# Moving steps between slots in a fused attention and mixture kernel, with fewer idle turns at the start

### Which function is being tuned?

```python
# B=8, H=8, S=576, D=64; DM=512
p_packed = sm_attn(p, k, v)               # p: 32 rows per head
x = sm_attn(q, p_packed, p_packed)        # -> (B, S, 512)

x_prev = shift(x, 1)
xk = mu_k * x + (1 - mu_k) * x_prev
xr = mu_r * x + (1 - mu_r) * x_prev
k = relu(xk @ w_k)                        # 512 x 1024
v = k * k @ w_v                           # 1024 x 512
x = sigmoid(xr @ w_r) * v

u = x + (x.T @ U @ V).T                   # U: 576 x 32, V: 32 x 576
out = u + relu(u @ w_ch1) @ w_ch2         # 512 x 2048, 2048 x 512
```

### Which lines change?

Four of the eight early pieces of each middle group go one or two slots later. The attention's `pp` of the second batch goes from slot 7 to 8, and one `outA` from 34 to 35. `mix` and `split` of `xr` for the second chunk leave slot 16 of the first one for slots 2 and 4 of the second; for the first chunk of the next group, the split of `xr` leaves slot 14 and comes at slot 3 of that group. 20 of 104 and 20 of 24 idle turns go. In phase two each split stands ahead of a tile sum, and the four sums of the last unit are spread over four products instead of two. The ten loads of v that stood ahead of an early piece are put four before and six behind it. ScalarE's scaling signals each of its four tiles instead of each two.

```diff
--- before.py
+++ after.py
@@ -69,7 +69,7 @@
 NG, NU = 2, 4
 NPROD = 7
 PIECES = 2 * 2 * NG * NU
-EARLY, FIRST_AT, EARLY_AT = 20, (23, 31, 38, 43), (1, 6, 11, 15, 21, 26, 31, 36)
+EARLY, FIRST_AT, EARLY_AT = 20, (23, 31, 38, 43), (1, 6, 11, 15, 22, 28, 32, 37)
 SLOTS_P = 3
 RW, RH = 11, 3
 MIX_AT = (9, 10, 12, 14)
@@ -77,7 +77,7 @@
 WEIGHTS_AFTER = {"pp": 4, "sm1": 2}
 
 
-IDLE_TURNS = {"first": 24, (0, "scores2"): 104, "k1": 24}
+IDLE_TURNS = {"first": 24, (0, "scores2"): 84, "k1": 4}
 
 
 FIRST, MIDDLE, LAST = range(3)
@@ -99,7 +99,7 @@
 
 
     if kind == FIRST:
-        third = batch_slots(15, 17, 20, 22, 23, 24, 25, 26, 28, 29, 31, 34, 36)
+        third = batch_slots(15, 17, 20, 22, 23, 24, 25, 26, 28, 29, 31, 35, 36)
         fourth = batch_slots(37, 38, 40, 42, 43, 44, 45, 46, 47, 49, 50, 53, 55)
     else:
         third = batch_slots(6, 8, 11, 13, 15, 16, 17, 19, 21, 23, 25, 28, 30)
@@ -107,7 +107,7 @@
     here = (3, {at: steps for at, steps in fourth.items() if at < CHUNKS * NSLOT})
     rest = (1, {at - CHUNKS * NSLOT: steps for at, steps in fourth.items() if at >= CHUNKS * NSLOT})
     if kind == FIRST:
-        second = {0: ("scores1",), 2: ("a",), 4: ("pv", "qA"), 5: ("qB",), 7: ("pp",), 9: ("scores2",),
+        second = {0: ("scores1",), 2: ("a",), 4: ("pv", "qA"), 5: ("qB",), 8: ("pp",), 9: ("scores2",),
                   10: ("sm1", "norm0"), 11: ("norm1",), 13: ("outA",), 14: ("outB",)}
         return [(1, second), (2, third), here]
     return [rest, (2, third), here] if kind == MIDDLE else [rest]
@@ -160,10 +160,14 @@
             items.append(("g", 3 * c, int(c == 2), 0))
         if not last_chunk:
 
-            at0 = (15, 15, 16, 16) if kind == FIRST and c == 0 else MIX_AT
+            at0 = (15, 15) if kind == FIRST and c == 0 else MIX_AT if c < 2 else MIX_AT[:3]
             for where, one in zip(at0, (("mix", 0), ("split", 0), ("mix", 1), ("split", 1))):
                 if at == where:
                     items.append(one + (c + 1,))
+        if kind == FIRST and c == 1 and at in (2, 4):
+            items.append(("mix" if at == 2 else "split", 1, 1))
+        if kind != FIRST and c == 0 and at == 3:
+            items.append(("split", 1, 0))
         if kind == FIRST and c == 0 and at in (1, 3):
             items.append(("mix" if at == 1 else "split", 1, 0))
         if kind == FIRST and c == 0 and at in (2, 4):
@@ -300,10 +304,10 @@
             items.append(("m2", g, pos, i))
             if g == 0 and e in TURN_AT and turns:
                 items += turns.pop(0)
-            if e < 2:
-                items += [("t", g, NU - 1, 2 * e), ("t", g, NU - 1, 2 * e + 1)]
             if e + RH < NPROD * NU:
                 items.append(("split", g, e + RH))
+            if e < NU:
+                items.append(("t", g, NU - 1, e))
             if ready:
                 items += ready.pop(0)
             if i == NU - 1 and pos == R11:
@@ -815,7 +819,7 @@
             h = int(step == "outB")
             dve.wait_ge(L.out_ps, 2 * n + h + 1)
             if mixes is not None:
-                dve.wait_ge(scaled_prev, mixes)
+                dve.wait_ge(scaled_prev, 2 * mixes)
             nc.vector.tensor_copy(x_cols(slot, 0, h), halves(L.reg[0])).then_inc(L.x_dve, 1)
 
     def segments(c, ft, shift):
@@ -844,15 +848,15 @@
                 last = nc.scalar.activation(mixed[:, ft, :].rearrange("p (a n) -> p a n", a=2),
                                             segments(c, ft, 1), ACT.Copy,
                                             scale=one_minus_mu[:, which, ft:ft + 1])
-            last.then_inc(scaled_prev, 1)
+                last.then_inc(scaled_prev, 1)
 
     def dve_mix(dve, C, c, which, batches, sides=(0, 1)):
 
         m = 2 * C + which
         x_ready(dve, batches)
         for side_ in sides:
-            dve.wait_ge(scaled_prev, 2 * m + side_ + 1)
             for ft in (2 * side_, 2 * side_ + 1):
+                dve.wait_ge(scaled_prev, CT * m + ft + 1)
                 out3 = mixed[:, ft, :].rearrange("p (a n) -> p a n", a=2)
                 last = nc.vector.scalar_tensor_tensor(out3, segments(c, ft, 0), mu[:, which, ft:ft + 1], out3,
                                                       ALU.mult, ALU.add)
@@ -1452,9 +1456,9 @@
             src = p[n, hp:H:2, :, 32 * dh:32 * dh + 32].rearrange("c n d -> n c d")
             eng.dma_start(att.pz[32 * quad:32 * quad + 32, :, :], src).then_inc(att.p_in, 16)
 
-    def load_v(eng, n, done):
+    def load_v(eng, n, done, part=range(VLOADS)):
         ge(eng, att.pv_ps, n)
-        for h in range(VLOADS):
+        for h in part:
             if h < H:
                 src = v[n, h, 0:1, :]
                 rows = bass.AP(src.tensor, src.offset, [[(TT - 1) * D, 4], [KB * D, 32], [1, (TT - 1) * D]])
@@ -1588,7 +1592,7 @@
 
                 sp.wait_ge(att.x_act, 2 * B)
                 sp.wait_ge(att.x_dve, 2 * B)
-                sp.wait_ge(scaled_prev, 4 * NCH)
+                sp.wait_ge(scaled_prev, 2 * CT * NCH)
                 sp.wait_ge(mix_ok, 4 * NCH)
                 pieces_stored(sp)
                 load_x2(0, 0)
@@ -1709,8 +1713,8 @@
                 early_piece(early_no(g, k))
                 if k == 2:
                     scale_p(2 * g + 3)
-                if k == 3:
-                    load_v(pool, 2 * g + 3, att.v_in)
+                if k in (3, 4):
+                    load_v(pool, 2 * g + 3, att.v_in, range(4) if k == 3 else range(4, VLOADS))
             if 2 * g + 4 < B:
                 load_v(pool, 2 * g + 4, att.v_in)
                 scale_p(2 * g + 4)
```

### What did one profiled run look like?

One profiled execution on the slowest core, in us unless ns is written; L12 is line 12 of the kernel. 1 busy time (PEld: TensorE's weight loads), 2 busy tenths in 40 slices (PEclk: granted clock), 3 DMA queues, 4 the chain that ended last, 5 costly groups with the idle time before them and its releaser, 6 DMA issues.

```text
span 1354.4 us, 21458 instructions
## 1 busy us (share of the span) xinstructions
PE 1317.4 (97%) x7666; PEld 1134.1 (84%) x7666; DVE 955.6 (71%) x1557; ACT 700.7 (52%) x1233; POOL 227.9 (17%) x328
## 2 busy tenths in 40 slices
PE   8899999989999999999999999999999999999997
PEld 7878787868887888888999999888888888888886
DVE  5886977776877876675568676847577576866557
ACT  4656555456555556543545554645355544645353
POOL 3712232323232103412002002000030002000000
PEclk9999999989999999999999999999999999999999
DMA  9646595738475612965878899787856886678766
GB/s 240 154 79 104 127 169 121 151 106 170 87 148 125 162 24 79 280 191 139 268 250 270 263 281 314 238 241 208 239 184 196 257 224 211 189 209 210 219 190 143
DMA packets 431577, 252.57 MB, mean 186 GB/s; under 512 B 311536, under 2 KB 350480, under 8 KB 431472
## 3 DMA queue, kind: packets, MB, share of 16 engines
q1 hardware_dynamic: 414768, 232.31, 64.6%
q0 software_dynamic: 10096, 17.78, 5.0%
q10 hardware_dynamic: 6608, 1.11, 0.5%
HBM read 201.25 MB, written 49.81 MB: 185 GB/s over the span
## 4 chain that ended last, share of the span: by engine, by line
PE 73%; DVE 6%; SPq 6%; DMA 2%; issue 2%; ACT 1%; POOL 0%; DVEq 0%; ACTq 0%
PE bank L1174 25%; PE bank L1260 25%; PE bank L919 8%; PE bank L905 6%; PE bank L884 6%; SPq L1446 4%; SPq L1584 1%; DMA w_parts<-early_out 1%; DVE mixed L857 1%; PE bank L1001 1%; PE bank L1073 1%; DVE kqT L763 1%; PE bank L709 1%; DVE xr_lo L876 1%; DMA x_scratch<-x 0%
## 5 line engine op out<-in xcount | busy, mean ns | idle before, releaser
L1260 PE MATMUL bank<-hid_parts,w_ring 128*128 128x512 f32 (+1 forms) x1680 | 352.6, 369 | 3.3 <-issue 2.2
L1174 PE MATMUL bank<-u_parts,w_ring 128*128 128x512 f32 (+1 forms) x1680 | 353.6, 368 | 0.8 <-DVE hid_raw L1219 0.8
L1260 PEld LDWEIGHTS bank<-hid_parts,w_ring 128*128 128x128 f32 x1680 | 303.9, 188 | 50.4 <-issue 10.8
L1174 PEld LDWEIGHTS bank<-u_parts,w_ring 128*128 128x128 f32 x1680 | 305.0, 188 | 40.3 <-issue 1.3
L1283 ACT ACTIVATE hid_parts<-hid_raw 128x512 fp32r<-128x512 f32 (+1 forms) x280 | 164.8, 589 | 139.4 <-PE bank L1260 138.4
L1289 DVE TENSOR_TENSOR hid_parts<-hid_raw,hid_parts 128x512 fp32r<-128x512 f32 (+1 forms) x280 | 179.8, 645 | 69.5 <-ACT hid_parts L1283 65.5
L905 PE MATMUL bank<-xk_hi,wk_hi 128*128 128x384 f32 x384 | 132.1, 344 | 0.8 <-DVE x L979 0.8
L905 PE MATMUL bank<-xk_lo,wk_hi 128*128 128x384 f32 x384 | 128.9, 336 | 0.0
L905 PE MATMUL bank<-xk_hi,wk_lo 128*128 128x384 f32 x384 | 128.9, 336 | 0.0
L919 PE MATMUL bank<-wv_hi,k_hi 128*128 128x512 f32 x288 | 113.5, 394 | 0.0
L939 ACT ACTIVATE square<-bank 128x384 f32<-128x384 f32 x96 | 47.0, 490 | 128.4 <-PE bank L905 102.5
(11 more groups left out here) (176 smaller groups left out, 1949.4 us busy)
## 6 DMA issues: line engine op xcount, KB each, us to landing
w_ring<-w_parts SPq DMA_DIRECT2D x560, 256.0 KB, 3.7
w_parts<-early_out SPq DMA_DIRECT2D x23, 896.0 KB, 5.0
x_scratch<-x SPq DMA_DIRECT2D x144, 64.0 KB, 2.0
kq_parts<-in_q SPq DMA_DIRECT2D x112, 72.0 KB, 2.4
w_parts<-piece_out SPq DMA_DIRECT2D x9, 896.0 KB, 4.7
kq_parts<-in_k SPq DMA_DIRECT2D x96, 72.0 KB, 4.4
x_tiles<-x_scratch SPq DMA_DIRECT2D x6, 1024.0 KB, 7.0
v_rows<-in_v POOLq DMA_DIRECT2D x41, 128.0 KB, 5.9
```

What stands on the lines that cost most here:

```text
L1174: last = nc.tensor.matmul(to, wring[:, e % RW, ct, a, :], uc[:, pos, b, ct, 0:w], start=(pos in FRESH and ct == 0 and a == 0 and b == 0), ...
L1260: last = nc.tensor.matmul(role(st, j, BANK_OF[pos])[:, 0:w], wring[:, e % RW, j, a, :], hid[:, no % RH, b, 0:w], start=(pos in FRESH and i ...
```

### What were the times without the change?

| | |
|---|---|
| median of 3 runs | 1353.87 us (1352.18 to 1355.19) |
| the profiled execution | 1356.26 us, span 1354.4 us |
| TensorE matmul busy | 1317.4 us (97%) |
| VectorE busy | 955.6 us (71%) |
| ScalarE busy | 700.7 us (52%) |
| GpSimd busy | 227.9 us (17%) |
| mean granted clock of TensorE | 0.989 |

### What was expected?

TensorE, busy 97% of the span, was taken as the bound. 7 + 2.3 + 2 + 1.2 = 12.5 us gave 1341.4 us; 1.4 us back as new waits made it 1342.8 us, range 1337.5 to 1350.5.

### Did it help?

The kernel now needs 0.58% less time.

The changed kernel takes 1345.29 us (median of 8, 1341.61 to 1348.16) against 1353.5 us of the kernel before (median of 8): a ratio of 0.9942, 95% interval 0.9927 to 0.9957. The time is inside the stated range and the gain is 8.2 us where 11.1 were forecast (from 1353.87 to 1342.8). The profiled execution took 1345.82 us, with a span of 1344.0 us.

What follows compares the result with a forecast made beforehand.

Steps and rivals of the forecast that it cites:

- the order of VectorE's work in phase two: Phase two, 1.9 us of idle time from 850 to 890 us: splits ahead of the tile sums win 1.2 us.
- The store waits in the two middle groups: Stalls ending at 275.7 and 425 us: next piece one slot later, part of v's loads moved, wins 7 of 11.4 us.
- The stall at 205 to 210 us: It waits for a store of x_scratch that the change does not touch, so nothing is won.
- The start: Fewer idle turns bring the first mixed matmul from 45.36 to about 42 us, 3.3 us; VectorE may take one back.
- pp one slot later: Meets TensorE's 1.8 us idle between 64 and 70 us and its clock of 0.86 in the ten after: 2 us.

### Why was the prediction right in its range and wrong in its parts?

**Main cause of the outcome: the order of VectorE's work in phase two.** The changed kernel took 1345.29 us against 1353.5, a ratio of 0.9942. With only phase two's order changed (each split ahead of a tile sum, four sums over four products) the kernel took 1346.58 us, a ratio of 0.9967 (0.9956 to 0.9977), 4.5 of the 8 us. With the old order put back into the changed kernel it took 1347.75 us, 0.9971 (0.9954 to 0.9988), so 3.9 us of the gain are lost by the ratios.

The forecast's sum had 1.2 us for the order, worked out from one stretch of idle time at 850 to 890 us. There it was nearly right: the second product that lies in this stretch went from 32.96 to 32.04 us. What it left out is that each of the ten second products (those that read hid_parts) has such a stall. Together they take 363.3 us before and 357.6 with the new order alone, 5.7 less. The view of waits shows them as ten waits of TensorE that ended in "issue", for which the profile names no releaser, and they make only 2.2 us there. One of them in the kernel before, on VectorE, then TensorE (start, us, engine, line, what):

```profile
1001.31 0.68 DVE L1289 TENSOR_TENSOR hid_parts<-hid_raw,hid_parts 128x512 fp32r<-128x512 f32 x1
1001.91 1.41 DVE L1239 TENSOR_TENSOR hid_raw<-hid_raw 128x512 f32<-128x512 f32 x2
1003.24 0.68 DVE L1289 TENSOR_TENSOR hid_parts<-hid_raw,hid_parts 128x512 fp32r<-128x512 f32 x1
...
998.15 5.64 PE L1260 MATMUL bank<-hid_parts,w_ring 128*128 128x512 f32 x24
1004.03 2.31 PE L1260 MATMUL bank<-hid_parts,w_ring 128*128 128x512 f32 x9 [0.24 <-issue]
```

Two tile sums of 1.41 us stand between two splits, behind two earlier sums. That TensorE stops for the second split is read from the times: the split ends at 1003.92 us, 5.8 us after the product's first matmul, and TensorE goes on at 1004.03. In the changed kernel a split is never behind more than one sum. The same split ends 4.3 us after the first matmul, and TensorE's row runs through:

```profile
992.29 0.69 DVE L1243 TENSOR_TENSOR hid_raw<-hid,hid_raw 128x512 f32<-128x512 f32 x1
993.04 0.69 DVE L1293 TENSOR_TENSOR hid_parts<-hid_raw,hid_parts 128x512 fp32r<-128x512 f32 x1
993.65 0.68 DVE L1243 TENSOR_TENSOR hid_raw<-hid_raw,hid 128x512 f32<-128x512 f32 x1
...
989.39 8.78 PE L1264 MATMUL bank<-hid_parts,w_ring 128*128 128x512 f32 x38
```

The idle time of 0.24 us understates the loss: this product takes 39.00 us before and 38.50 after, from its first matmul to the next first product, and the one ahead of it 38.65 and 38.08. The order edit does two things, a split ahead of the sums and the sums spread over more products, and no run tells their shares apart.

In the three traces with the old order phase two lasts 718.9 to 720.5 us, in the seven with the new one 713.2 to 716.8. The changed kernel's own trace has the largest of the latter, with a first product of 33.3 us that took 31.2 before; so the two profiled executions show 2.1 us in phase two, where the timed kernels show 4.5.

**The store waits in the two middle groups (7 us forecast, 0.7 measured): the first step was right, the gain was not.** This is the largest miss. The forecast was that ScalarE's next piece, one slot later, would no longer keep TensorE without a bank. So it was: 7.0 us of waits for ScalarE's square became 1.0. With the early pieces and v's loads put back, the waits for the square were 7.4 us again, and the kernel took 1345.77 us against 1345.29, a ratio of 0.9947 (0.9927 to 0.9966). The difference of the ratios is 0.7 us and may be some 3 us either way, but not 7. The stall had moved. ScalarE still waits for the store, 2.7 us in place of 4.2, and then for VectorE; the sigmoid comes late and the products of v stand 2.0 us for it in each group. In the first group the granted clock falls to 0.62 from 277 to 281 us behind it, where the forecast had counted the fall as part of the gain; in the second it stays at 1.00. With the moved pieces there are also 2.6 us of waits for packed, with the old slots put back 0.2. ScalarE in the changed kernel:

```profile
267.19 0.95 ACT L1397 ACTIVATE early_out<-early_raw 128x896 fp32r<-128x896 f32 x1 [2.74 <-DMA w_parts<-early_out]
...
273.83 0.52 ACT L932 ACTIVATE k_hi<-square 128x384 fp32r<-128x384 f32 x1 [3.26 <-DVE square L972]
274.38 1.28 ACT L956 ACT_TABLE_LOAD   x1
275.67 1.09 ACT L956 ACTIVATE x<-bank 128x512 f32<-128x512 f32 x2
```

The step that failed is pricing a stall by its idle time and clock without asking what stands next on the same chain.

**The stall at 205 to 210 us (nothing forecast): wrong.** The forecast put it down to a store of x_scratch that the change does not touch, which the chain of waits showed with 6.51 us. VectorE waited only 0.22 us for that store. What came on VectorE ahead of x2s_lo, the low part for which TensorE waited, was a queue of work with no larger gap than that, with 1.83 us of xr_lo in it; the change takes that split out. In the kernel before:

```profile
199.24 1.83 DVE L876 TENSOR_TENSOR xr_lo<-mixed,xr_hi 128x768 fp32r<-128x768 f32 x2
...
208.46 0.68 DVE L1012 TENSOR_TENSOR x2s_lo<-x,x2s_hi 128x512 fp32r<-128x512 f32 x1
```

and in the changed kernel:

```profile
203.32 0.68 DVE L1016 TENSOR_TENSOR x2s_lo<-x,x2s_hi 128x512 fp32r<-128x512 f32 x1
...
209.92 1.83 DVE L880 TENSOR_TENSOR xr_lo<-mixed,xr_hi 128x768 fp32r<-128x768 f32 x2
```

With the split alone put back, TensorE's wait for x2s_lo was 2.2 us instead of 0.5. The kernel took 1345.58 us, though, 0.9948 (0.993 to 0.9966), against 0.9942. In its trace the next wait for the sigmoid fell from 2.0 to 1.2 us, and no fall of the clock followed it. The stall's cause is shown, and so is that it is worth nothing measurable by itself here.

**The start (3.3 us forecast, of which 2.3 entered the sum): the step came true in the main, its worth depends on the rest.** The first mixed matmul went from 45.36 to 42.05 us. Part of these 3.3 us is spread: it starts at 42.8 to 45.4 us in the four traces with all idle turns and at 41.6 to 43.2 in the six with fewer, 2.4 us earlier in the mean. With the new order in phase two alone beside it, cutting the idle turns did not help: 0.9978 (0.9967 to 0.9989) with them cut, 0.9967 with them kept. Only with the moves in phase one beside it is there a gain: undoing the cut in the changed kernel gave 1348.24 us, 0.9966 (0.9951 to 0.9981). Where the early start goes without the moves is not shown. The median of the mean granted clocks was 0.990 with the turns cut and 0.993 with them kept. But the clock alone does not set the time: with the early pieces and v's loads put back it was 0.991 at 1345.77 us, and with all moves but neither new order nor cut turns 0.994 at 1352.57 us. The earlier start also meets a DMA: in four of the six traces with fewer idle turns TensorE waits 1.1 to 1.8 us for v's load in the first chunk, in the other two 0.2 or nothing; in the four with all turns it waits nothing to 0.9.

**pp one slot later (2 us forecast): wrong.** TensorE's wait of 1.8 us for packed in the first chunk went, and one of 2.5 us for packedT came, since ScalarE has only one slot between pp and scores2 to copy it. With pp and the second chunk's mixing put back, the kernel took 1342.49 us, 0.9928 (0.9913 to 0.9942): no gain from them, and perhaps a cost.

**What adds up.** All the moves in phase one, with v's loads divided and ScalarE's finer signals, but the old order and all idle turns, took 1352.57 us, 1.0003 (0.9991 to 1.0015); beside the new order they won nothing either (0.9966 against 0.9967), and nor did the cut of idle turns without the moves. Both together win about 3 us (0.9942 against 0.9967). With the old order, too, the cut is worth 0.0032 beside the moves (0.9971 against 1.0003). That the gain of phase one is a joint one is measured, close to the edge of the intervals. Why it is joint is not settled: one reading is that each part removes waits on one chain, VectorE's and SyncE's queue into ScalarE, where the next member takes its place; the traces show this for single stalls, not for the sum. The executions of one kernel spread by 3 to 9 us, so that one trace can't price a part of phase one.

**The point and the range.** That the point came within 2.5 us is luck: two errors cancelled in part. 9.9 us were forecast for phase one (11.1 less 1.2), and 3.7 are what the measured 8.2 leave beside the order's 4.5; for that order only 1.2 were forecast. The range of 13 us is wide enough that either error alone would have stayed inside it, so its holding says little for the parts.

### What carries over to other kernels?

Look in the view of waits for short waits with a high count: ten of 0.2 us at one instruction in a repeating stage cost 5.7 us of that stage, more than their idle time says and more than shortening the two longest stalls won. Putting what TensorE waits for ahead of what it doesn't wait for, on the engine that feeds it, and spreading the rest, removed them. Price such a stall from how long the stage takes with and without it, and then count how often it comes. Before a stall is priced, follow its chain to the next instruction that the same late engine feeds, since the wait may only move there. And take parts out one at a time with timed runs: two parts that were each worth nothing measurable alone were worth about 3 us together.

### What did the runs show of the hardware?

An instruction of VectorE took twice as long while GpSimd was busy. In the kernel before, a square of 128 x 384 elements, whose two inputs both come from the on-chip memory, took 1.09 us while GpSimd made low parts of weights and 0.52 us just after:

```profile
64.75 1.09 DVE L968 TENSOR_TENSOR square<-square 128x384 f32<-128x384 f32 x1
...
69.25 0.52 DVE L968 TENSOR_TENSOR square<-square 128x384 f32<-128x384 f32 x1
```

GpSimd's row of the same time:

```profile
64.58 3.53 POOL L1688 TENSOR_TENSOR wv_lo<-stage_x,wv_hi 128x256 fp32r<-128x256 f32 x4 [1.44 <-ACT wv_hi L1794]
```

The Trainium skill, "GPSIMD Engine Reference", section 1, Specifications, says that GpSimd's interfaces to the on-chip memory are shared with VectorE and that instructions of VectorE with two inputs there contend. By that rule the first chunk is slow on VectorE as long as GpSimd works on the weights, and the trace agrees, with 1.09 against 0.52 us for the same instruction.

An idle stretch of 2.0 us of TensorE was followed by a lower clock in one place and not in another. In the changed kernel the wait for the sigmoid that ends at 276.32 us was followed by 0.62 over 277 to 281 us, and the like wait in the second group by 1.00 over 426 to 431 us.

Cutting 40 idle turns of 0.12 us went with a lower median clock only beside early pieces at their old slots: 0.990 with the cut (the median of 11 executions) against 0.993 without (of 12), both with the new order in phase two and no moves. Beside the moves it was 0.994 with the cut and 0.993 without. So the runs show no general price of the cut in clock.
